# The order of VectorE's step and the engine that builds the bias tables, in a windowed attention with two feed-forward layers

## The chip, the cores and the metric

One core of a Trainium2 chip runs the whole program. The metric is the time of one execution on the device in microseconds, as the median of several runs. One execution of the kernel before was also profiled, and the rows below come from it.

## The reference

Attention over 2 batches, 8 heads, 768 positions and head size 64, with a mask and a bias that depends on the distance:

```python
rel = pos[:, None] - pos[None, :]
is_global = pos[None, :] < n_global                     # 8
is_local = (rel >= 0) & (rel < n_local)                 # 96
dist = np.where(is_global & ~is_local, n_local, np.abs(rel))
scores = scale * q @ k.T - slopes[h] * dist, masked by is_global | is_local
a = softmax(scores); attn_out = a @ v
```

Then a gated feed-forward layer (each position mixed with the one before it by `mu_k` and `mu_r`, `relu(xk @ w_k)**2 @ w_v` times `sigmoid(xr @ w_r)`), and a second one with a normalisation and a residual (512 to 2048 to 512). All is in 32-bit floats.

## The kernel before, in words

The program has two phases. The **attention** goes through 24 cells (3 blocks of 256 positions, 2 batches, 4 pairs of heads). Only the keys that a row can see are computed: 232 columns, which are 8 global ones, 96 before the block and 128 of the block. The **feed-forward** phase goes through 90 units of weights of 512 KB each, and TensorE is the engine that works there.

Each engine has its own instruction stream, written by hand as a software pipeline: in step i an engine does its share of cell i, and of cells i-1, i-2 and i-3. Semaphores are the only links. Line numbers are those of the kernel before.

- TensorE (`tensor`): scores of cell i (L444, 4 matmuls into PSUM banks that exist once, so it waits until all four maxima of cell i-1 are read, `top`), the weighted values of cell i-2 (L479), the transposes of the probabilities of cell i-1 (L459), the turned reciprocals of cell i-2, called the spread (L467).
- ScalarE (`scalar`): the copy of the turned reciprocals of cell i-3 (`scale_x`, L640), four exponentials of cell i (L627), the copy of half of the turned probabilities of cell i-1 (`pT`, L634). In steps 12, 15, 18, 21 it also makes a mix for the feed-forward phase (L661), in the step after each its upper half (L666), and in steps 14, 17 and 20 the upper half of one unit of weights (L646).
- VectorE (`vector`): x of cell i-3 (L806, waits for `scale_x`), then four bias-and-maximum instructions of cell i (L786: scores from PSUM plus the bias table, with the row's extreme), the reciprocal of cell i-1 (L792), the other half of `pT` of cell i-1 (L799), which waits for its transposes. In the steps named above it adds its part of the mix (L813) and the lower half (L818).
- GpSimd (`gpsimd`): the denominator of cell i (L400, waits for the four exponentials), then the copy that spreads the reciprocal of cell i-1 over 256 columns (L406). In the feed-forward phase it makes the lower half of every unit of weights (L412).

The bias of a head is one table of 128 x 232 in bf16, a multiple of a distance table. There are three distance tables: `dist_first` (first 128 rows of block 0), `dist` (second half of each block, "odd") and `dist_even` (first half of blocks 1 and 2), whose columns are those of `dist` in another order. For 8 heads that makes 24 tables. `TABLES` lists them in pairs; VectorE builds the first two pairs during the setup (`dve_setup`, at about 8 us), and one or two entries of `TABLES`, two instructions each (L773), at the end of each of the steps 0 to 4. The four copies that make `dist_even` (L922) stand at the end of step 1.

SyncE loads cells four ahead (L367, L371), and the first three units of weights after cells 8, 11 and 14 (L384).

Of the kernel before, what the change touches and what calls it, by code (L numbers as in the profile page):

```python
# [11 lines left out]
ALU = mybir.AluOpType  # L12
AX = mybir.AxisListType

P = 128
# [3 lines left out]
def windowed_attention_mlp(nc, q, k, v, qk_cells, v_cells, n_global, n_local, mu_k, mu_r, w_k, w_v, w_r, g_ln, w_ch1, w_ch2, out):  # L19
    B, H, S, D = q.shape  # L20
# [5 lines left out]
    G, L = 8, 96  # L26
# [9 lines left out]
    CELLS = NBLK * PAIRS  # L36
# [4 lines left out]
    with ExitStack() as ctx:  # L41
# [3 lines left out]
        def sem(name):  # L45
            return ctx.enter_context(nc.semaphore(name))
# [19 lines left out]
        def ab(name, shape, dt=F32):  # L66
            return att.enter_context(nc.sbuf_tensor(name, shape, dt))
# [8 lines left out]
        dist = ab("dist", [P, WG])  # L76
        dist_first, dist_even = ab("dist_first", [P, WG]), ab("dist_even", [P, WG])
# [4 lines left out]
        table = {kind: ab(f"table_{kind}", [P, H, WG], BF16) for kind in ("first", "odd", "even")}  # L82
# [33 lines left out]
            return a.rearrange("p b n -> p (b n)")  # L116


        pool_const, const, tab, om_done = (sem(n) for n in ("pool_const", "const", "tab", "om_done"))
        d_const, d_counts = sem("d_const"), sem("d_counts")  # L120
        d_qk, d_v = ([sem(f"{n}{slot}") for slot in range(4)] for n in ("d_qk", "d_v"))
        s_full, pv_done = ([sem(f"{n}{u}") for u in range(2)] for n in ("s_full", "pv_done"))
# [15 lines left out]


        POOL_IDENT, POOL_REL, POOL_COL, POOL_ALL = 2, 3, 4, 8  # L140
        C_DIST, C_EVEN, C_ALL = 21, 25, 30

# [19 lines left out]
        def spread_view(c):  # L164
            return bank[:, O_BANK[c % 2], HB:2 * HB]

        TABLES = [("first", 0), ("odd", 0), ("first", 1), ("odd", 1), ("first", 2), ("odd", 2), ("first", 3), ("odd", 3),
                  ("even", 0), ("even", 1), ("even", 2), ("even", 3)]

        def table_of(c, j):  # L170
            blk, _, hp = cell_at(c)
            kind = "odd" if j else "even" if blk else "first"
            return kind, hp
# [219 lines left out]
                load_unit(sp, u)  # L393


        def pool_den(po, c):
            po.wait_ge(probs_done, 4 * c + 4)
            if c >= 2:
                po.wait_ge(spread, c - 1)
            po.tensor_scalar(den[:, c % 2, :], total[:, c % 2, :], 1e-9, None, ALU.add).then_inc(den_done, 1)  # L400

        def pool_spread(po, c):
            po.wait_ge(recip_done, c + 1)
            if c >= 2:
                po.wait_ge(spread_full, c - 1)
            po.tensor_copy(recip[c % 2][:, :, :], den[:, c % 2, :].unsqueeze(2).broadcast_to([P, 4, D])).then_inc(spread, 1)  # L406

        def pool_weights(po, u):
            po.wait_ge(w_hi, u + 1)
            if u >= 2:  # L410
                po.wait_ge(unit, u - 1)
            po.tensor_tensor(wlo[u % 2][:, :], raw[u % NW][:, :], whi[u % NW].bitcast(F32), ALU.subtract).then_inc(w_lo, 1)  # L412

        def gpsimd(po):
            po.memset(ident[:, :], 0.0).then_inc(pool_const, 1)
            po.wait_ge(pool_const, 1)
            po.affine_select(out=ident[:, :], in_=ident[:, :], compare_op=ALU.not_equal, fill=1.0, base=0, pattern=[[-1, P]],
                             channel_multiplier=1).then_inc(pool_const, 1)
            po.iota(rel_i[:, :], pattern=[[-1, W]], base=L, channel_multiplier=1).then_inc(pool_const, 1)
            po.iota(col_i[:, :], pattern=[[1, P]], base=0, channel_multiplier=0).then_inc(pool_const, 1)  # L420
            for x in probs:
                po.memset(x[:, :, WG:2 * P], 0.0).then_inc(pool_const, 1)
            po.wait_ge(pool_const, POOL_ALL)
            for c in range(CELLS):
                pool_den(po, c)
                if c >= 1:
                    pool_spread(po, c - 1)
            pool_spread(po, CELLS - 1)
            po.wait_ge(spread, CELLS)
            pool_weights(po, 0)  # L430
            pool_weights(po, 1)
            branch(po, load_flag(po), general_pool)
            for u in range(2, NU):
                pool_weights(po, u)
# [332 lines left out]

        def dve_table(ve, n):
            kind, hp = TABLES[n]
            ve.wait_ge(const, C_EVEN if kind == "even" else C_DIST)  # L770
            d = {"first": dist_first, "odd": dist, "even": dist_even}[kind]
            for h in (2 * hp, 2 * hp + 1):
                ve.tensor_scalar(table[kind][:, h, :], d[:, :], -2.0 ** (-8.0 * (h + 1) / H) * D ** 0.5, None, ALU.mult).then_inc(tab, 1)  # L773

        def dve_maximum(ve, c):
            if c >= 2:
                ve.wait_ge(pT_full, 2 * (c - 1))
            else:
                ve.wait_ge(pool_const, POOL_ALL)
            for j in range(2):  # L780
                kind, hp = table_of(c, j)
                ve.wait_ge(tab, 2 * TABLES.index((kind, hp)) + 2)
                for u in range(2):
                    n = 2 * j + u
                    ve.wait_ge(s_full[u], 2 * c + j + 1)
                    ve.tensor_tensor_reduce(probs[2 * (c % 2) + j][:, u, 0:WG], score_view(j, u), table[kind][:, 2 * hp + u, :], -D ** -0.5, 3e38, ALU.add, ALU.min,  # L786
                                            ntop[:, c % 2, n:n + 1]).then_inc(top, 1)

        def dve_recip(ve, c):
            ve.wait_ge(den_done, c + 1)  # L790
            d = den[:, c % 2, :]
            ve.reciprocal(d, d).then_inc(recip_done, 1)  # L792

        def dve_pT(ve, c):
            ve.wait_ge(pT_full, 2 * c + 2)
            if c >= 2:
                for u in range(2):
                    ve.wait_ge(pv_done[u], c - 1)
            ve.tensor_copy(pT[2 * (c % 2) + 1][:, :, :, :], pT_view(1)).then_inc(pT_dve, 1)  # L799

        def dve_x(ve, c):
            blk, b, hp = cell_at(c)
            for u in range(2):
                ve.wait_ge(pv_done[u], c + 1)
            ve.wait_ge(scale_done, c + 1)
            ve.tensor_tensor(xT[:, hp, b, 1 + blk * HB:1 + (blk + 1) * HB], x_view(c), scale_x[:, :], ALU.mult).then_inc(xT_done, 1)  # L806
# [109 lines left out]
            dve_table(ve, 0)  # L916
            dve_table(ve, 1)

        def dve_even(ve):
            ve.wait_ge(const, C_DIST)  # L920
            for to, fr, w in ((0, G + L, P - L), (P - L, G, L), (P, 0, G), (P + G, G + P, L)):
                ve.tensor_copy(dist_even[:, to:to + w], dist[:, fr:fr + w]).then_inc(const, 1)  # L922

        def dve_flag(ve):
            for n, (x, op, bound) in enumerate(((n_glob, ALU.is_lt, 0.0), (n_glob, ALU.is_gt, float(G)), (n_loc, ALU.is_lt, 1.0), (n_loc, ALU.is_gt, float(L)))):
                ve.tensor_scalar(tests[:, n:n + 1], x[:, :], bound, None, op).then_inc(const, 1)
# [6 lines left out]
        def vector(ve):  # L933
            dve_setup(ve)
            for i in range(STEPS + 1):
                if 0 <= i - 3 < CELLS:
                    dve_x(ve, i - 3)
                if i < CELLS:
                    dve_maximum(ve, i)
                if 0 <= i - 1 < CELLS:  # L940
                    dve_recip(ve, i - 1)
                    dve_pT(ve, i - 1)
                if i in MIX_AT:
                    dve_mix(ve, 0, MIX_AT.index(i), 1)
                if i - 1 in MIX_AT:
                    dve_mix_lo(ve, 0, MIX_AT.index(i - 1), 1)
                for n in (2 + 2 * i, 3 + 2 * i):
                    if n < len(TABLES):
                        dve_table(ve, n)
                if i == 1:  # L950
                    dve_even(ve)
                elif i == 2:
                    dve_flag(ve)
                elif i == 6:
                    chosen = load_flag(ve)
            branch(ve, chosen, general_vector)
            for u in range(NU):
                kind, i, blk = UNITS[u]
                if kind != "y":
                    dve_evacuate(ve, u, 0)  # L960
                if kind in "krc":
                    dve_evacuate(ve, u, 1)
                if u in (0, 1):
                    dve_mix(ve, 0, 4 + 2 * u)
                    dve_mix_lo(ve, 0, 4 + 2 * u)
                if kind == "v" and blk + 1 < NBLK:
                    dve_mix(ve, blk + 1, 2 * i)
                    dve_mix_lo(ve, blk + 1, 2 * i)
                if u - 1 in V_LAST:
                    dve_centre(ve, V_LAST[u - 1], 0)  # L970
                if u - 2 in V_LAST:
                    dve_centre(ve, V_LAST[u - 2], 2)
                if kind == "c" and i in (1, 2):
                    dve_token_stats(ve, blk, 2 * i - 2)
                if kind == "c" and i == 4:
                    dve_std(ve, blk)
                if kind == "y" and i == YU - 1:
                    dve_out(ve, blk)
# [45 lines left out]
```

## Time and profile before

| what | value |
|---|---|
| median of 3 runs | 562.44 us (561.43 to 562.48) |
| the profiled execution | 561.04 us |
| its span in the trace | 559.2 us |
| TensorE busy | 529.4 us (95%) |
| VectorE busy | 224.5 us (40%) |
| ScalarE busy | 262.6 us (47%) |
| GpSimd busy | 205.3 us (37%) |
| TensorE's granted clock | 1.00 in all slices |

The span is the stretch from the first to the last recorded instruction; the time of the execution holds 1.8 us more around it. Busy time counts each engine's instructions, and a matmul's end is modelled, so a busy TensorE is not TensorE at its peak. Times in a timeline count from the span's start. In a row, the bracket gives the engine's idle time just before the instruction and what ended it. Instructions on one engine overlap a little: the next can start before the one ahead of it has ended.

### The profile page before, as it was taken

The numbers are of one execution on the slowest core, as the hardware profiler recorded it, in microseconds if no ns is written. First come the engines' busy times: TensorE is split into PE (matmuls) and PEld (weight loads), VectorE is DVE, ScalarE is ACT, GpSimd is POOL, SyncE is SP. The second block draws the span as 40 slices with busy tenths as digits, with TensorE's granted clock in tenths as the row PEclk, the third lists the DMA queues.
The fourth block names the chain that finished last, engine by engine and source line by source line (L and its number), as shares of the span: only waits on it lengthen the run. The fifth ranks groups of instructions, "written<-read, shape, count | busy, mean of one in ns | idle before, by whom it ended". The sixth has DMA issues, their size and how long they took to land.

```text
span 559.2 us, 7642 instructions
## 1 busy us (share of the span) xinstructions
PE 529.4 (95%) x2760; PEld 427.4 (76%) x2760; DVE 224.5 (40%) x551; ACT 262.6 (47%) x518; POOL 205.3 (37%) x138
## 2 busy tenths in 40 slices
PE   3999777799999999999999999999999999999997
PEld 2777665688887888888888878888888888888885
DVE  5866566564388403310026872232333103321002
ACT  3677777576467544532125775444324122443210
POOL 1211111435353353444444433433434443353431
PEclk9999999999999999999999999999999999999999
DMA  5355432133322322323234223223232234323211
GB/s 170 112 185 177 159 112 89 34 106 89 112 77 77 112 76 81 108 80 108 87 102 167 98 76 100 89 76 112 76 113 76 92 96 164 100 75 114 75 39 75
DMA packets 51735, 56.85 MB, mean 102 GB/s; under 512 B 4081, under 2 KB 40945, under 8 KB 51697
## 3 DMA queue, kind: packets, MB, share of 16 engines
q1 hardware_dynamic: 48096, 53.19, 30.5%
q10 hardware_dynamic: 3600, 3.16, 1.7%
q8 instruction: 23, 0.38, 0.3%
q14 instruction: 16, 0.12, 0.1%
HBM read 53.19 MB, written 3.15 MB: 101 GB/s over the span
## 4 chain that ended last, share of the span: by engine, by line
PE 82%; ACT 9%; issue 4%; DVE 3%; ACTq 0%; DVEq 0%
PE bank L525 14%; PE bank L580 8%; PE bank L512 8%; PE bank L514 8%; PE bank L579 8%; PE bank L583 8%; ACT probs L627 6%; PE bank L517 6%; PE bank L519 6%; PE bank L541 4%; PE bank L544 4%; PE bank L540 4%; PE bank L479 2%; ACT pT L634 2%; PE bank L562 1%
## 5 line engine op out<-in xcount | busy, mean ns | idle before, releaser
L412 POOL TENSOR_TENSOR wlo<-raw,whi 128x1024 fp32r<-128x1024 f32 x78 | 188.4, 2416 | 252.2 <-PE bank L525 143.0
L646 ACT ACTIVATE whi<-raw 128x1024 fp32r<-128x1024 f32 x78 | 82.3, 1056 | 90.3 <-PE bank L583 90.3
L844 DVE SCALAR_TENSOR_TENSOR up_lo<-bank,up_hi 128x512 fp32r<-128x512 f32 x48 | 33.2, 692 | 109.3 <-ACT up_hi L694 109.3
L512 PE MATMUL bank<-z_hi,whi 128*128 128x512 f32 x192 | 75.9, 396 | 0.0
L580 PE MATMUL bank<-whi,up_lo 128*128 128x512 f32 x192 | 75.8, 395 | 0.0
L579 PE MATMUL bank<-whi,up_hi 128*128 128x512 f32 x192 | 75.7, 394 | 0.0
L514 PE MATMUL bank<-z_lo,whi 128*128 128x512 f32 x192 | 75.7, 394 | 0.0
L583 PE MATMUL bank<-wlo,up_hi 128*128 128x512 f32 x192 | 75.6, 394 | 0.0
L694 ACT ACTIVATE up_hi<-bank 128x512 fp32r<-128x512 f32 x48 | 28.6, 597 | 75.1 <-PE bank L525 75.1
L627 ACT ACTIVATE probs<-probs,ntop 128x232 f32<-128x232 f32 x96 | 45.7, 477 | 28.9 <-DVE ntop L786 28.9
L517 PE MATMUL bank<-up_lo,whi 128*128 128x512 f32 x144 | 57.0, 396 | 0.9 <-DVE x_f L853 0.9
L519 PE MATMUL bank<-up_lo,whi 128*128 128x512 f32 x144 | 56.8, 394 | 0.0
L877 DVE SCALAR_TENSOR_TENSOR x_tok<-bank,rstd,x_tok 128x512 f32<-128x512 f32 x12 | 9.0, 751 | 109.2 <-PE bank L583 109.2
L525 PE MATMUL bank<-z_hi,wlo 128*128 128x512 f32 x192 | 52.4, 395 | 0.0
L579 PEld LDWEIGHTS bank<-whi,up_hi 128*128 128x128 f32 x192 | 36.1, 188 | 8.5
L525 PEld LDWEIGHTS bank<-z_hi,wlo 128*128 128x128 f32 x192 | 36.1, 188 | 8.4
L583 PEld LDWEIGHTS bank<-wlo,up_hi 128*128 128x128 f32 x192 | 36.1, 188 | 8.4
L512 PEld LDWEIGHTS bank<-z_hi,whi 128*128 128x128 f32 x192 | 36.1, 188 | 8.4
L580 PEld LDWEIGHTS bank<-whi,up_lo 128*128 128x128 f32 x192 | 36.1, 188 | 8.3
L514 PEld LDWEIGHTS bank<-z_lo,whi 128*128 128x128 f32 x192 | 36.1, 188 | 8.3
L444 PE MATMUL bank<-qk_cell 64*128 64x232 f32 x192 | 27.4, 405 | 14.9 <-DVE ntop L786 9.7
L525 PE MATMUL bank<-up_lo,wlo 128*128 128x512 f32 x144 | 39.4, 396 | 0.0
(96 smaller groups left out, 748.4 us busy)
## 6 DMA issues: line engine op xcount, KB each, us to landing
raw<-in_moe_w_ch SPq DMA_DIRECT2D x48, 512.0 KB, 3.5
qk_cell<-in_qk_cells SPq DMA_DIRECT2D x24, 308.0 KB, 3.3
raw<-in_moe_w_k SPq DMA_DIRECT2D x12, 512.0 KB, 3.4
raw<-in_moe_w_v SPq DMA_DIRECT2D x12, 512.0 KB, 3.8
v_cell<-in_v_cells SPq DMA_DIRECT2D x24, 192.0 KB, 2.4
raw<-in_moe_w_r SPq DMA_DIRECT2D x6, 512.0 KB, 3.6
out<-x_tok ACTq DMA_DIRECT2D x12, 256.0 KB, 2.4
counts_i<-in_n_global ACTq DMA_DIRECT2D x1, 1.0 KB, 4.3
```

Source lines behind the costliest of these rows:

```text
L412: po.tensor_tensor(wlo[u % 2][:, :], raw[u % NW][:, :], whi[u % NW].bitcast(F32), ALU.subtract).then_inc(w_lo, 1)
L512: pe.matmul(o, hi[:, a], z_hi[:, c, :], start=c == 0, stop=False, skip_group_check=True)
L514: pe.matmul(o, hi[:, a], z_lo[:, c, :], start=False, stop=False, skip_group_check=True)
L517: pe.matmul(o, hi[:, a], xm_hi[:, n, :], start=c == 0, stop=False, skip_group_check=True)
L519: pe.matmul(o, hi[:, a], xm_lo[:, n, :], start=False, stop=False, skip_group_check=True)
L525: ins = pe.matmul(o, lo[:, a], x, start=False, stop=c == C - 1, skip_group_check=True)
L579: pe.matmul(o, up_hi[:, f, ts], hi[:, w], start=f == 0, stop=False, skip_group_check=True)
L580: pe.matmul(o, up_lo[:, f, ts], hi[:, w], start=False, stop=False, skip_group_check=True)
L583: ins = pe.matmul(o, up_hi[:, f, ts], lo[:, w], start=False, stop=end, skip_group_check=True)
L627: ac.activation(p_u, p_u, ACT.Exp, bias=ntop[:, c % 2, n:n + 1], scale=-1.0, accum_out=total[:, c % 2, n:n + 1]).then_inc(probs_done, 1)
L646: ac.activation(whi[u % NW], raw[u % NW][:, :], ACT.Copy).then_inc(w_hi, 1)
L844: ve.scalar_tensor_tensor(up_lo[:, tile, :], g_bank(use), 0.0, up_hi[:, tile, :].bitcast(F32), ALU.max, ALU.subtract).then_inc(up_lo_done, 1)
```

## The change

VectorE's step is written in another order: the four maxima of cell i and the reciprocal of cell i-1 come first, x of cell i-3 after them, and then the copy of `pT`. VectorE builds only the first two entries of `TABLES` (two heads of `first`, two of `odd`, four instructions). The other ten entries, 20 instructions, and the four copies of `dist_even` move to GpSimd: four entries ahead of its first denominator, two behind the denominator of cell 0, `dist_even` behind that of cell 1, and one entry behind each of those of cells 2 to 5, each time ahead of the spreading copy. Two semaphores are new, `tab_pool` and `even`.

```diff
@@
+        def pool_table(po, n):
+            kind, hp = TABLES[n]
+            if kind == "even":
+                po.wait_ge(even, 4)
+            else:
+                po.wait_ge(const, C_DIST)
+            d = {"first": dist_first, "odd": dist, "even": dist_even}[kind]
+            for h in (2 * hp, 2 * hp + 1):
+                po.tensor_scalar(table[kind][:, h, :], d[:, :], table_scale(h), None, ALU.mult).then_inc(tab_pool, 1)
+
+        def pool_even(po):
+            for to, fr, w in ((0, G + L, P - L), (P - L, G, L), (P, 0, G), (P + G, G + P, L)):
+                po.tensor_copy(dist_even[:, to:to + w], dist[:, fr:fr + w]).then_inc(even, 1)
@@
             po.wait_ge(pool_const, POOL_ALL)
+            for n in range(2, 6):
+                pool_table(po, n)
             for c in range(CELLS):
                 pool_den(po, c)
+                if c == 0:
+                    pool_table(po, 6)
+                    pool_table(po, 7)
+                elif c == 1:
+                    pool_even(po)
+                elif c < 6:
+                    pool_table(po, c + 6)
                 if c >= 1:
                     pool_spread(po, c - 1)
@@
             for j in range(2):
                 kind, hp = table_of(c, j)
-                ve.wait_ge(tab, 2 * TABLES.index((kind, hp)) + 2)
+                n = TABLES.index((kind, hp))
+                if n < 2:
+                    ve.wait_ge(tab, 2 * n + 2)
+                else:
+                    ve.wait_ge(tab_pool, 2 * n - 2)
@@
             for i in range(STEPS + 1):
-                if 0 <= i - 3 < CELLS:
-                    dve_x(ve, i - 3)
                 if i < CELLS:
                     dve_maximum(ve, i)
                 if 0 <= i - 1 < CELLS:
                     dve_recip(ve, i - 1)
+                if 0 <= i - 3 < CELLS:
+                    dve_x(ve, i - 3)
+                if 0 <= i - 1 < CELLS:
                     dve_pT(ve, i - 1)
                 if i in MIX_AT:
                     dve_mix(ve, 0, MIX_AT.index(i), 1)
                 if i - 1 in MIX_AT:
                     dve_mix_lo(ve, 0, MIX_AT.index(i - 1), 1)
-                for n in (2 + 2 * i, 3 + 2 * i):
-                    if n < len(TABLES):
-                        dve_table(ve, n)
-                if i == 1:
-                    dve_even(ve)
-                elif i == 2:
+                if i == 2:
                     dve_flag(ve)
```

The first place is VectorE from the end of step 8 into step 9. An ISA row that writes `probs` is one bias-and-maximum instruction, and the ISA row behind it reads its accumulator into `ntop`. Before:

```order
L786 ISA ntop 128x1
L792 RECIPROCAL den<-den 128x4
L799 COPY pT<-bank 128x512
L806 TENSOR_TENSOR xT<-bank,scale_x 128x256
L786 ISA probs,ntop<-bank,table_even 128x232
L786 ISA ntop 128x1
```

And with the change:

```order
L816 ISA ntop 128x1
L822 RECIPROCAL den<-den 128x4
L836 TENSOR_TENSOR xT<-bank,scale_x 128x256
L829 COPY pT<-bank 128x512
L816 ISA probs,ntop<-bank,table_even 128x232
L816 ISA ntop 128x1
```

The multiplication that writes `xT` stood ahead of the maxima of its step, behind the copy of `pT` of the step before; now it stands between the reciprocal and the copy of `pT`, and the maxima follow that copy at once.

The second place is GpSimd from the end of its setup to the first spreading copy. Before:

```order
L419 IOTA rel_i 128x224
L420 IOTA col_i 128x128
L422 MEMSET probs 128x2x24 x4
L400 TENSOR_SCALAR den<-total 128x4 x2
L406 COPY recip<-den 128x256
```

With the change:

```order
L407 TENSOR_SCALAR table_odd<-dist 128x232 x2
L407 TENSOR_SCALAR table_first<-dist_first 128x232 x2
L407 TENSOR_SCALAR table_odd<-dist 128x232 x2
L417 TENSOR_SCALAR den<-total 128x4
L407 TENSOR_SCALAR table_first<-dist_first 128x232 x2
L407 TENSOR_SCALAR table_odd<-dist 128x232 x2
L417 TENSOR_SCALAR den<-total 128x4
L411 COPY dist_even<-dist 128x32
L411 COPY dist_even<-dist 128x96
L411 COPY dist_even<-dist 128x8
L411 COPY dist_even<-dist 128x96
L423 COPY recip<-den 128x256
```

Two denominators stood ahead of the first spreading copy; now 12 table instructions and four copies stand there as well.

## Rows read from the trace of the kernel before

**Rows 1.** Busy time by stretch, feed-forward phase: stretch, its length, busy time and count by engine, clock

```profile
109.18:559.20 450.02, 445.86 (x1946) 361.37 (x1945) 152.38 (x224) 188.18 (x267) 186.03 (x77) 1.00 0.30 95
```

**Rows 2.** Timeline, step 10 into 11: start, length, engine, line, instruction, idle time before it

```profile
45.94 1.09 PE L459 MATMUL bank<-ident,probs 128*128 128x128 f32 x8
...
46.87 0.38 PE L467 MATMUL bank<-ident,recip 128*128 128x128 f32 x2
...
47.07 0.69 DVE L799 COPY pT<-bank 128x512 f32<-128x512 f32 x1
...
47.18 1.05 PE L444 MATMUL bank<-qk_cell 64*128 64x232 f32 x8
...
47.84 0.57 ACT L634 ACTIVATE pT<-bank 128x512 f32<-128x512 f32 x1
...
48.32 0.37 ACT L640 ACTIVATE scale_x<-bank 128x256 f32<-128x256 f32 x1
...
48.56 1.10 PE L479 MATMUL bank<-pT,v_cell 104*64 104x128 f32 x16 [0.33 <-ACT pT L634]
48.82 0.43 DVE L806 TENSOR_TENSOR xT<-bank,scale_x 128x256 f32<-128x256 f32 x1 [1.05 <-ACT scale_x L640]
49.16 0.39 DVE L786 CUSTOM_DVE_ANT_0 probs<-bank,table_even 128x232 f32<-128x232 f32 x1
...
49.59 0.49 ACT L627 ACTIVATE probs<-probs,ntop 128x232 f32<-128x232 f32 x1 [0.90 <-DVE ntop L786]
49.59 1.10 PE L459 MATMUL bank<-ident,probs 128*128 128x128 f32 x8
```

**Rows 3.** The same timeline, step 12, in which a mix is made

```profile
53.24 0.49 ACT L627 ACTIVATE probs<-probs,ntop 128x232 f32<-128x232 f32 x1 [0.91 <-DVE ntop L786]
...
55.62 0.71 ACT L661 ACTIVATE x_f<-xT,omk 128x512 f32<-128x512 f32 x1
...
56.36 0.75 DVE L813 SCALAR_TENSOR_TENSOR x_f<-xT,muk,x_f 128x512 f32<-128x512 f32 x1 [1.30 <-ACT x_f L661]
...
57.03 0.42 DVE L806 TENSOR_TENSOR xT<-bank,scale_x 128x256 f32<-128x256 f32 x1
...
57.80 0.49 ACT L627 ACTIVATE probs<-probs,ntop 128x232 f32<-128x232 f32 x1 [1.20 <-DVE ntop L786]
```

**Rows 4.** The same timeline, step 14, with a unit of weights

```profile
62.20 0.49 ACT L627 ACTIVATE probs<-probs,ntop 128x232 f32<-128x232 f32 x1 [1.14 <-DVE ntop L786]
...
64.58 1.04 ACT L646 ACTIVATE whi<-raw 128x1024 fp32r<-128x1024 f32 x1
...
65.53 0.36 ACT L640 ACTIVATE scale_x<-bank 128x256 f32<-128x256 f32 x1
...
66.02 0.43 DVE L806 TENSOR_TENSOR xT<-bank,scale_x 128x256 f32<-128x256 f32 x1 [2.23 <-PE bank L479]
...
66.80 0.49 ACT L627 ACTIVATE probs<-probs,ntop 128x232 f32<-128x232 f32 x1 [0.91 <-DVE ntop L786]
```

**Rows 5.** The same timeline, TensorE: transposes of cell 1, spread of cell 0, transposes of cell 11

```profile
16.56 1.09 PE L459 MATMUL bank<-ident,probs 128*128 128x128 f32 x8
...
17.49 0.38 PE L467 MATMUL bank<-ident,recip 128*128 128x128 f32 x2
...
53.24 1.09 PE L459 MATMUL bank<-ident,probs 128*128 128x128 f32 x8
```

**Rows 6.** VectorE's tables: length in ns (least, median, most), first and last start in us

```profile
L773 DVE TENSOR_SCALAR table_first<-dist_first x8: 271/273/280, 8.2 to 18.5; 128x232 bf16<-128x232 f32 x8
```

**Rows 7.** GpSimd in the attention, the same view: denominators and spreading copies

```profile
L400 POOL TENSOR_SCALAR den<-total x24: 220/220/393, 11.6 to 104.9; 128x4 f32<-128x4 f32 x24
...
L406 POOL COPY recip<-den x24: 396/396/509, 14.6 to 106.3; 128x256 f32<-128x256 f32 x24
```

**Rows 8.** Timeline: the denominator that ran beside VectorE's tables, GpSimd

```profile
18.60 0.39 POOL L400 TENSOR_SCALAR den<-total 128x4 f32<-128x4 f32 x1 [3.64 <-ACT probs L627]
```

**Rows 9.** The page's costliest groups: GpSimd's lower halves, count, busy us, mean ns

```profile
L412 POOL TENSOR_TENSOR wlo<-raw,whi 128x1024 fp32r<-128x1024 f32 x78 | 188.4, 2416 | 252.2 <-PE bank L525 143.0
```

More of the change, by code:

```diff
@@ L116, in flat @@
             return a.rearrange("p b n -> p (b n)")
-        pool_const, const, tab, om_done = (sem(n) for n in ("pool_const", "const", "tab", "om_done"))
+        pool_const, const, tab, tab_pool, even, om_done = (sem(n) for n in ("pool_const", "const", "tab", "tab_pool", "even", "om_done"))
         d_const, d_counts = sem("d_const"), sem("d_counts")
@@ L140, in windowed_attention_mlp @@
         POOL_IDENT, POOL_REL, POOL_COL, POOL_ALL = 2, 3, 4, 8
-        C_DIST, C_EVEN, C_ALL = 21, 25, 30
+        C_DIST, C_ALL = 21, 26
         S_BANK, P_BANK, O_BANK = (0, 1, 2, 3), (4, 5), (6, 7)
@@ L168, in windowed_attention_mlp, with table_scale @@
                   ("even", 0), ("even", 1), ("even", 2), ("even", 3)]
+        def table_scale(h):
+            return -2.0 ** (-8.0 * (h + 1) / H) * D ** 0.5
         def table_of(c, j):
@@ L769, in dve_table @@
             kind, hp = TABLES[n]
-            ve.wait_ge(const, C_EVEN if kind == "even" else C_DIST)
-            d = {"first": dist_first, "odd": dist, "even": dist_even}[kind]
+            ve.wait_ge(const, C_DIST)
+            d = {"first": dist_first, "odd": dist}[kind]
             for h in (2 * hp, 2 * hp + 1):
-                ve.tensor_scalar(table[kind][:, h, :], d[:, :], -2.0 ** (-8.0 * (h + 1) / H) * D ** 0.5, None, ALU.mult).then_inc(tab, 1)
+                ve.tensor_scalar(table[kind][:, h, :], d[:, :], table_scale(h), None, ALU.mult).then_inc(tab, 1)
         def dve_maximum(ve, c):
@@ L917, in dve_setup @@
             dve_table(ve, 1)
[L919 to L922, printed above, removed]
         def dve_flag(ve):
```

## The prediction, made before the changed kernel ran

> **What bounds the kernel now.** I read the trace in this order: busy time by stretch, who waited for whom, and then the timeline of three kinds of steps. By stretch, the feed-forward phase is 450.0 us long and TensorE is busy for 445.9 of them [rows 1]. It gets nothing from this change and it starts when the attention ends, so whatever the attention gives back comes off the end as it is.
>
> In the attention nobody is full. In a plain step (3.65 us, transposes at 45.94 to transposes at 49.59) the chain closes like this [rows 2]: the exponentials wait 0.90 us for the maxima, the maxima stand behind the multiplication for x on VectorE (48.82), that waited 1.05 us for ScalarE's `scale_x` (48.32), and `scale_x` is behind the exponentials and the `pT` copy of the step before. So VectorE idles, with the scores long there (TensorE began them at 47.18), only because x stands first. TensorE has the least room: 0.93 us transposes, 0.31 spread, then scores, then 0.33 of idle time until `pT` is copied, then 1.03 weighted values [rows 2].
>
> In a step with a mix (4.56 us) the chain is exponentials, `pT`, ScalarE's mix, VectorE's mix, x, maxima [rows 3]. In a step with a unit of weights (4.60 us) x waits even longer, 2.23 us, and the exponentials 0.91 [rows 4].
>
> **The order of the step, plain steps.** With the maxima first, the loop through `scale_x` and x is open: x needs `scale_x` of its own step, but nothing of that step needs x (TensorE wants it a step later). What is left is ScalarE, 2.38 us from the first exponential to the end of `pT` (53.24 to 55.62, [rows 3]) and under 0.37 of `scale_x`, 2.75 in all; VectorE, four maxima of at most 0.39, a copy of 0.69 and x of 0.43, under 2.7; and TensorE [rows 2]. TensorE becomes the bound: 0.93 + 0.31 + 1.03 and the scores. How long the scores hold it when nothing waits is shown nowhere, since a wait always follows. Their group is 1.05 long, an upper bound. The transposes' group of 1.09 lets the next start 0.16 before its end, the weighted one of 1.10 lets it 0.07 before; so 0.89 to 0.98, and I take 0.93. The step is 3.20 us, with 3.16 and 3.32 as its ends.
>
> From the transposes of cell 1 (16.56) to those of cell 11 (53.24) there are 10 steps in 36.68 us [rows 5]. At 3.20 they take 32.0: **4.7 us less** (5.1 to 3.5). VectorE's tables get no term of their own: 20 instructions of 0.27 [rows 6] are at most 5.4 us, spread over five steps in most of which VectorE idled a microsecond for x; the 10 steps are only 0.2 us longer than 10 x 3.65, and without the tables TensorE's 3.20 holds in all of them.
>
> There is a second piece. Now the exponentials of cell 12 begin together with the transposes of cell 11 (both 53.24, [rows 3, 5]). With the change the maxima follow the `pT` copy at once. That copy starts 1.13 after the transposes (47.07 against 45.94), holds VectorE for up to 0.69, and the first maximum is read by ScalarE 0.43 later (49.16 to 49.59) [rows 2]: 2.25 us after one group of transposes, so about 1.0 ahead of the next. **1.0 us less** where the mixes begin.
>
> **Steps 12 to 22.** Four have a mix and four its lower half. There VectorE's part waits for ScalarE's, which is behind the exponentials, and the maxima of the next step are behind VectorE's part: this wait stays. Only x goes out of the chain, 57.03 to the maxima, that is 0.77 to the exponentials less the 0.43 of above, 0.34 [rows 3]. 8 x 0.34 = **2.7 us less**. Three have a unit of weights: VectorE has nothing to do there that waits for ScalarE, so the maxima are early and ScalarE runs without a gap: 2.38 to 64.58, 0.95 to 65.53, 0.3 for `scale_x`, 3.65 instead of 4.60 [rows 4]. 3 x 0.95 = **2.9 us less**. TensorE's 3.2 is under all of these.
>
> **Tables on GpSimd.** The price of one 128 x 232 multiplication there is not in the trace. From below it is bounded by 0.40, the copy of 128 x 256 [rows 7]; from above by 0.77, the 0.22 of a denominator [rows 7] and 232 elements at the rate of the two-input subtraction, 2416 ns for 1024 [rows 9]. It reads one tensor, as the copy does: I take 0.42. The queue: the distance tables are there at 8.2 us [rows 6]. Eight instructions (the second cell's maxima are the first that need any), the denominator of cell 0, four instructions, that of cell 1, four turning copies (0.25 each, between 0.22 and 0.40), then the spreading copy that TensorE wants at 17.49 [rows 5]. Sum: 8.2 + 12 x 0.42 + 2 x 0.22 + 1.0 + 0.4 = 15.1. It fits with 2.4 us to spare; the limit is 0.62 per table. For cells 2 to 5, two tables (0.84) before the spreading copy: TensorE reaches the spread some 2.0 us (weighted values 1.03, transposes 0.93) after the `pT` before, and 0.22 + 0.84 + 0.4 is 1.5. So the tables on GpSimd cost **0**, covered by its idle time.
>
> But GpSimd's first tables start at 8.2 us together with VectorE's own four, and those are in the chain of the start. Beside VectorE's tables one denominator took 0.39 instead of 0.22 [rows 7, 8], so the two engines get in each other's way; in that row GpSimd lost and VectorE did not. I take **0.4 us more**: VectorE waits for one table of GpSimd. The ends are 0 (as in that row) and 1.3 (it waits for one at each of three gaps). The Trainium skill (SBUF — State Buffer, § Who interferes with whom) says that such an instruction of VectorE and any of GpSimd exclude each other for a whole instruction, and that the one that starts first blocks the other; the row of the denominator agrees, and by that rule alone the 1.3 would be possible.
>
> The same skill (GPSIMD Engine Reference, § 4.1 Engine selection) speaks against the move: elementwise work belongs on VectorE, two-input work being about twice as slow on GpSimd and one-input work about as fast. The rows agree as far as they go: 2416 ns for a subtraction of 1024 columns, 0.40 us for a copy of 256 [rows 7, 9].
>
> Loads: SyncE's and ScalarE's queues get nothing new, and the cells are loaded four ahead. The end of the attention (last exponentials to first weights) keeps its order and I leave its length as it is.
>
> **Sum.** 4.7 + 1.0 + 2.7 + 2.9 - 0.4 = 10.9 us less. The profiled execution took 561.04, so 550.1; it lay 1.4 below the median of 562.44, and against that I expect **551.5**.
>
> **Rivals.**
> 1. *VectorE and GpSimd take turns at the start.* Three of VectorE's four tables wait for one of GpSimd's, 1.3 instead of 0.4: 10.0 less, 552.4. For it: the 0.39. Against it: VectorE's tables of that kind took 280 ns at most against a median of 273 [rows 6]. By the skill's rule of above, this is how it comes out if GpSimd starts first.
> 2. *The spread is late.* At 0.77 per table, 12 of them are 1.8 us more than at the limit of 0.62: TensorE waits at the first spread. 9.1 less, 553.3. For it: the two-input rate; against it: the copy.
> 3. *TensorE's step doesn't shrink.* If the scores and what is around them hold it for what they do now (0.33 idle time hidden in another wait, as when the `pT` copy of VectorE comes late), the 4.7 falls to 0.2, what ten steps are over 3.65, and the 1.0 goes: 5.4 less, 557.0. For it: TensorE is at 91% of such a step; against it: the idle time ends with ScalarE's `pT`, which now comes earlier.
> 4. *Slower: a table costs GpSimd far more.* GpSimd has not written bf16 in this trace. Above 0.62 each 0.1 us per table costs 1.2 us at the start; above 1.29 (two tables, 0.22 and 0.4 fill 3.20) the four steps of cells 2 to 5 stretch too, by two tables each. Both eat up the 10.9 at about 1.4 us per table; at 2 us the kernel is some 11 us slower, 573. It is 3.5 times what the copy shows. Every denominator is behind tables in GpSimd's queue, VectorE's reciprocal waits for that, and `pT` stands behind the reciprocal.
>
> **Chances.** The forecast (9.9 to 12.0 less) 0.60; rival 1 0.12; rival 2 0.08; rival 3 0.12; rival 4, slower, 0.04; the rest, 0.04, is a small net gain or nothing. Faster by over 0.2% (1.1 us, about what a measurement of this kernel can tell from no change) 0.94, within 0.02, slower 0.04. The range: all small terms on the good side, 3.16 and no cost at the start, give 11.8 less and with the scatter of the runs 549.8; on the other side rivals 1 and 2 together with 3.32 give 562.44 - 6.9 = 555.5.
>
> **What would show it.** Right: in plain steps the transposes start 3.2 us apart and TensorE has no idle time before the weighted values; x begins after the maxima and waits for nothing that matters; mix steps of 4.2 and 4.1 us, weights steps of 3.65; GpSimd's tables near 0.42 and the first spread at TensorE not waiting; the feed-forward phase still 450 us, beginning near 98.5 instead of 109.2. Wrong: exponentials that wait for anything but TensorE's pace in plain steps, VectorE's first four tables stretched by over a microsecond, or a denominator that starts microseconds after its exponentials.

## The result, and the profile after

The changed kernel took 553.91 us (median of 4 runs, 553.09 to 554.76) against 562.2 (median of 4, 561.43 to 562.48): 8.3 us less, a ratio of 0.9855 with a 95% interval of 0.9833 to 0.9876. The forecast was 551.5, with a range of 549.8 to 555.5. The profiled execution took 553.26, and its span is 8.0 us shorter than that of before. The profile page's line on the span:

```profile
span 551.2 us, 7642 instructions
```

The feed-forward phase, in the view of busy time by stretch, has the length that it had [rows 1], and it begins at 101.18 instead of 109.18. So all 8.0 us come from the attention:

```profile
101.18:551.20 450.02, 445.87 (x1946) 360.93 (x1945) 152.59 (x224) 188.20 (x267) 185.36 (x77) 1.00 0.31 95
```

Timeline of the changed kernel, a plain step (start, length, engine, line, instruction, idle time before it), the stretch that answers to [rows 2]:

```profile
45.14 1.10 PE L485 MATMUL bank<-ident,probs 128*128 128x128 f32 x8
...
45.33 0.39 DVE L836 TENSOR_TENSOR xT<-bank,scale_x 128x256 f32<-128x256 f32 x1
...
46.07 0.38 PE L493 MATMUL bank<-ident,recip 128*128 128x128 f32 x2
...
46.27 0.69 DVE L829 COPY pT<-bank 128x512 f32<-128x512 f32 x1 [0.55 <-PE bank L485]
...
46.38 1.05 PE L470 MATMUL bank<-qk_cell 64*128 64x232 f32 x8
...
46.78 0.37 ACT L666 ACTIVATE scale_x<-bank 128x256 f32<-128x256 f32 x1
47.22 0.40 DVE L816 CUSTOM_DVE_ANT_0 probs<-bank,table_even 128x232 f32<-128x232 f32 x1 [0.25 <-PE bank L470]
...
47.37 1.10 PE L505 MATMUL bank<-pT,v_cell 104*64 104x128 f32 x16
...
48.40 1.09 PE L485 MATMUL bank<-ident,probs 128*128 128x128 f32 x8
```

The transposes are 3.26 us apart instead of 3.65, and TensorE's groups follow each other: 0.93, 0.31, 0.99 (46.38 to 47.37), 1.03. No row of TensorE has an idle bracket. The multiplication for x (45.33) begins without a wait behind the maxima and the reciprocal, and nobody waits for it; `scale_x` of the next step (46.78) is no longer in anybody's way. VectorE's maxima (47.22) now wait 0.25 us for the scores, that is, for TensorE.

The step with a mix, timeline, which answers to [rows 3]:

```profile
50.91 0.49 ACT L653 ACTIVATE probs<-probs,ntop 128x232 f32<-128x232 f32 x1 [0.51 <-DVE ntop L816]
...
53.30 0.71 ACT L687 ACTIVATE x_f<-xT,omk 128x512 f32<-128x512 f32 x1
...
54.04 0.75 DVE L843 SCALAR_TENSOR_TENSOR x_f<-xT,muk,x_f 128x512 f32<-128x512 f32 x1 [0.56 <-ACT x_f L687]
54.71 0.39 DVE L816 CUSTOM_DVE_ANT_0 probs<-bank,table_even 128x232 f32<-128x232 f32 x1
...
55.14 0.49 ACT L653 ACTIVATE probs<-probs,ntop 128x232 f32<-128x232 f32 x1 [0.87 <-DVE ntop L816]
```

4.23 us instead of 4.56. Behind VectorE's part of the mix (54.04) come the maxima at once (54.71); x is gone from between them, and the wait for ScalarE's part stays. The step with weights, which answers to [rows 4], 3.58 us (59.22 to 62.80) instead of 4.60:

```profile
61.59 1.04 ACT L672 ACTIVATE whi<-raw 128x1024 fp32r<-128x1024 f32 x1
...
62.54 0.36 ACT L666 ACTIVATE scale_x<-bank 128x256 f32<-128x256 f32 x1
62.80 0.48 ACT L653 ACTIVATE probs<-probs,ntop 128x232 f32<-128x232 f32 x1
```

ScalarE goes from the weights to `scale_x` and to the exponentials with no idle time.

What did not come out as forecast is at the start. GpSimd's tables, by line (lengths in ns: least, median, most; first and last start):

```profile
L407 POOL TENSOR_SCALAR table_even<-dist_even x8: 787/790/793, 20.3 to 31.3; 128x232 bf16<-128x232 f32 x8
L407 POOL TENSOR_SCALAR table_first<-dist_first x6: 782/784/928, 8.4 to 15.9; 128x232 bf16<-128x232 f32 x6
```

and the timeline from the first of them:

```profile
8.26 0.66 DVE L799 TENSOR_SCALAR table_first<-dist_first 128x232 bf16<-128x232 f32 x2
8.41 1.68 POOL L407 TENSOR_SCALAR table_first<-dist_first 128x232 bf16<-128x232 f32 x2 [5.99 <-DVE dist_first L945]
```

The three pairs of GpSimd's tables behind this one, with no table of VectorE beside them, are 1.54 us long and start 1.51 us apart, so one table stands for 0.76 in the queue, not 0.42. VectorE's own two pairs took 0.66 (8.26) and 0.63 beside them instead of 0.46. The first denominator, the reciprocal that waits for it, and the first spread:

```profile
14.69 0.23 POOL L417 TENSOR_SCALAR den<-total 128x4 f32<-128x4 f32 x1
14.95 0.18 DVE L822 RECIPROCAL den<-den 128x4 f32<-128x4 f32 x1 [1.31 <-POOL den L417]
...
17.58 1.10 PE L485 MATMUL bank<-ident,probs 128*128 128x128 f32 x8
...
19.44 0.40 POOL L423 COPY recip<-den 128x256 f32<-128x256 f32 x1
...
19.90 0.44 PE L493 MATMUL bank<-ident,recip 128*128 128x128 f32 x2 [1.22 <-POOL recip L423]
...
22.28 1.09 PE L485 MATMUL bank<-ident,probs 128*128 128x128 f32 x8
```

And from the timeline of the kernel before, the transposes of cell 2:

```profile
20.17 1.09 PE L459 MATMUL bank<-ident,probs 128*128 128x128 f32 x8
```

The denominator of cell 0 ran at 14.69 with VectorE's reciprocal waiting 1.31 us for it (and `pT` behind it); that of cell 1 held up the next reciprocal as long. What counts is the spreading copy. GpSimd's queue runs from its first table (8.41) to the end of that copy (19.84) with no recorded wait, and TensorE's first spread starts at 19.90 where it started at 17.49 [rows 5]. The transposes of cell 2 come behind it, 2.1 us later than before. From there on the plain steps are 3.26 us.

The transposes of cell 1 started 1.0 us late too (17.58 against 16.56, [rows 5]), but that did not set the time. In two other executions with the same start, those of "GpSimd's price" and "The change once more" below, they started at 16.80 and 16.38, and the first spread still came at 19.86 and 19.91. The scores ahead of these transposes (L470 here) were 1.92 us long in this execution and 1.26 and 1.05 in the others; the runs do not show why.

### The profile page after: what moved, and what is told of

Its sections match the earlier page's. It is cut to its first block, busy times and chain, and to the rows that moved or that the text cites. A ratio compares the mean times of both kernels' runs of the same rounds, so it can differ in the third digit from the quotient of the medians.

```text
span 551.2 us, 7642 instructions
## 1 busy us (share of the span) xinstructions
PE 529.2 (96%) x2760; PEld 426.8 (77%) x2760; DVE 221.5 (40%) x527; ACT 262.5 (48%) x518; POOL 221.1 (40%) x162
## 4 chain that ended last, share of the span: by engine, by line
PE 87%; ACT 6%; issue 3%; DVE 2%; POOL 0%; DVEq 0%; ACTq 0%
PE bank L551 14%; PE bank L606 8%; PE bank L538 8%; PE bank L605 8%; PE bank L540 8%; PE bank L609 8%; PE bank L543 6%; PE bank L545 6%; PE bank L567 4%; PE bank L570 4%; PE bank L566 4%; ACT probs L653 3%; PE bank L505 2%; PE bank L470 2%; PE bank L485 2%
## 5 line engine op out<-in xcount | busy, mean ns | idle before, releaser
L470 PE MATMUL bank<-qk_cell 64*128 64x232 f32 x192 | 27.9, 412 | 10.5 <-DVE ntop L816 5.4
```

Source lines behind the costliest of these rows:

```text
L470: pe.matmul(score_view(j, u), qk_cell[c % 4][head, j * P:(j + 1) * P], qk_cell[c % 4][head, HB + j * P:HB + j * P + WG], start=True, stop=True
```

## The experiments

Each kernel was run beside the kernel before on the same chip. "The change" is the changed kernel. The diffs are shortened: waits, helpers and counts that follow from the lines shown are left out.

### The order without the tables

```diff
             po.wait_ge(pool_const, POOL_ALL)
-            for n in range(2, 6):
-                pool_table(po, n)
             for c in range(CELLS):
                 pool_den(po, c)
-                if c == 0:
-                    pool_table(po, 6)
-                    pool_table(po, 7)
-                elif c == 1:
-                    pool_even(po)
-                elif c < 6:
-                    pool_table(po, c + 6)
@@ def vector(ve):
+                for n in (2 + 2 * i, 3 + 2 * i):
+                    if n < len(TABLES):
+                        dve_table(ve, n)
+                if i == 1:
+                    dve_even(ve)
```

> The changed kernel with its new order in VectorE's step, but all 24 tables and the turn of the columns on VectorE again, where they stood before. Theory A (GpSimd's table takes 0.75 us from start to start, 12 of them stand ahead of the first spread, and that put the start of the attention back by 2.1 us, while VectorE's own tables are nearly free in the new order): the transposes of cell 2 start near 20.2 us as before the change, not at 22.3, the plain steps stay 3.25, and the kernel is 9.0 to 9.6 us faster than the one before, so faster than the change by about 1. Rival B (most of the gain comes from the tables leaving VectorE): VectorE's tables stretch steps 0 to 4 and the gain is 5 or less. Rival C (the start is late for a reason that has nothing to do with the tables, such as TensorE's clock): the transposes of cell 2 still start near 22.3 and the gain is 7 to 7.5.

551.27 us (median of 5), ratio 0.982 (0.9806 to 0.9835). Theory A holds in its mechanism, and its size was too small: the gain is 10.8 us by the medians and 10.1 by the ratio (9.7 in span between the profiled executions), where 9.0 to 9.6 was expected. TensorE's rows at the start, timeline:

```profile
16.37 1.09 PE L476 MATMUL bank<-ident,probs 128*128 128x128 f32 x8
...
20.20 1.09 PE L476 MATMUL bank<-ident,probs 128*128 128x128 f32 x8
```

Transposes of cell 2 at 20.20, 2.1 us earlier than with the change; the feed-forward phase begins at 99.39, 9.8 us earlier than before and 1.8 earlier than with the change. VectorE's tables cost a little in the new order: two of the first five steps are 3.35 and 3.52 us instead of 3.26.

### The tables without the order

```diff
             for i in range(STEPS + 1):
+                if 0 <= i - 3 < CELLS:
+                    dve_x(ve, i - 3)
                 if i < CELLS:
                     dve_maximum(ve, i)
                 if 0 <= i - 1 < CELLS:
                     dve_recip(ve, i - 1)
-                if 0 <= i - 3 < CELLS:
-                    dve_x(ve, i - 3)
```

> The kernel before with only the tables and the turn of the columns on GpSimd, x first in VectorE's step. Theory A: the start comes out about 2 us late by the transposes of cell 2 and VectorE's relief in steps 1 to 4 gives some of it back: between 0.3 faster and 2 slower than before, about 0.5 us slower; plain steps stay at 3.65 us. Rival B (the tables carry the gain): 3 us or more faster.

563.65 us (median of 11), ratio 1.0024 (1.0015 to 1.0033): slower than before, by 1.4 us (1.6 by the medians). Later plain steps are 3.65, as before. At the start the same thing happens as with the change, and worse. TensorE's rows, timeline:

```profile
16.58 1.09 PE L485 MATMUL bank<-ident,probs 128*128 128x128 f32 x8
...
19.84 0.44 PE L493 MATMUL bank<-ident,recip 128*128 128x128 f32 x2 [2.17 <-POOL recip L423]
...
21.19 1.79 PE L505 MATMUL bank<-pT,v_cell 104*64 104x128 f32 x16
...
22.91 1.97 PE L485 MATMUL bank<-ident,probs 128*128 128x128 f32 x8
```

TensorE waits 2.17 us for the first spread and comes to the transposes of cell 2 at 22.91, 2.7 us later than before. Part of this is TensorE's clock: in the stretch from 22 to 24 us it was granted 0.50, and the weighted values at 21.19 and the transposes at 22.91 are 1.79 and 1.97 long where they are 1.10 and 1.09 before. Nine of the eleven runs have a mean granted clock of 0.996 or 0.997 (563.57 to 563.79); the two at 0.999 took 562.30 and 562.42, where the runs of the kernel before at 0.999 lie at 561.5 to 562.1. By these times the late spread costs about 0.4 us as such and another 1.3 by the clock that falls after it. The runs at 0.999 have no trace, so this split is argued and not shown. The mean clock is no price by itself either: the kernel before also has runs at 0.996 and 0.997, and they are only 0.4 us longer than its runs at 0.999.

The two halves of the change have opposite signs: the order is worth 10 to 11 us by itself (562.09 to 551.27), the tables cost 1.4 to 1.6 alone, and 2 on top of the order (551.2 against 553.1 to 553.3, all at a granted clock of 1.000).

### GpSimd's price

Single instructions were added to the change in GpSimd's idle time, with results that nobody reads:

```diff
+            if c == 7:
+                po.tensor_scalar(scr32[:, 0, :], dist[:, :], 0.5, None, ALU.mult)
+            elif c == 8:
+                po.tensor_scalar(scr16[:, 0, :], dist[:, :], 0.5, None, ALU.mult)
+            elif c == 9:
+                po.tensor_copy(scr32[:, 1, :], dist[:, :])
+                po.tensor_copy(scr16[:, 1, :], dist[:, :])
+            elif c == 10:
+                po.tensor_scalar(scr16[:, 2, 0:P - 12], dist[:, 0:P - 12], 0.5, None, ALU.mult)
+            elif c == 11:
+                po.tensor_tensor(scr16[:, 3, :], dist[:, :], dist_even[:, :], ALU.mult)
```

> The changed kernel with single GpSimd instructions added in idle time behind the spreads of cells 7 to 11: a multiplication 128x232 from 32 to 32 bits, the same to bf16, a copy 128x232 to 32 bits and one to bf16, a multiplication of 116 columns to bf16, and a product of two tensors of 232 columns to bf16. Theory A1 (the multiplication by a constant is itself slow on GpSimd, 2.5 ns per column whatever the type): 0.78 for both types of result, 0.50 for 116 columns, and 0.37 for both copies. Rival A2 (the bf16 result costs): 0.40 for the multiplication to 32 bits, 0.78 to bf16, and the copy to bf16 near 0.78 too. Rival A3 (VectorE's work beside it costs): values between these that differ from run to run.

GpSimd's groups of this run, by line and shape (count, busy us and mean ns, idle time before):

```profile
L418 POOL TENSOR_SCALAR scr<-dist 128x232 bf16<-128x232 f32 x1 | 0.8, 793 | 0.0
L416 POOL TENSOR_SCALAR scr<-dist 128x232 f32<-128x232 f32 x1 | 0.8, 792 | 0.0
L425 POOL TENSOR_TENSOR scr<-dist,dist_even 128x232 bf16<-128x232 f32 x1 | 0.7, 674 | 0.0
L423 POOL TENSOR_SCALAR scr<-dist 128x116 bf16<-128x116 f32 x1 | 0.5, 502 | 0.0
L420 POOL COPY scr<-dist 128x232 f32<-128x232 f32 x1 | 0.4, 382 | 0.0
L421 POOL CAST scr<-dist 128x232 bf16<-128x232 f32 x1 | 0.4, 379 | 0.0
```

A1, in all of its numbers. The type of the result costs nothing (793 against 792, 379 against 382). The multiplication by a constant has 2.5 ns per column ((793 - 502) / 116), where the copy of the same tensor takes half the time in all. A product of two tensors of the same shape is even a little cheaper, 674. The tables of the change itself, of the same shape, were priced the same in the first 20 us and behind them (784 and 790 in the median), so it is the instruction's own price and not that of its neighbours. Each shape ran once in this run.

### Tables split between the two

```diff
-            for n in range(2, 6):
-                pool_table(po, n)
             for c in range(CELLS):
                 pool_den(po, c)
-                if c == 0:
-                    pool_table(po, 6)
-                    pool_table(po, 7)
-                elif c == 1:
+                if c == 1:
                     pool_even(po)
-                elif c < 6:
+                elif 2 <= c < 6:
                     pool_table(po, c + 6)
@@ def vector(ve):
+                for n in (2 + 2 * i, 3 + 2 * i):
+                    if n < 8:
+                        dve_table(ve, n)
```

> The new order, VectorE makes all tables of the first block (12 more instructions, at the ends of steps 0 to 2 as before), GpSimd only the turn of the columns and the even tables, behind the denominators of cells 1 to 5. Theory A: nothing stands ahead of the first denominator and the first spread on GpSimd but four small copies, so the start is that of the kernel before (transposes of cell 2 near 20.2) and the even tables are free: 9 to 10 us faster than before, level with the order alone or up to 0.5 better. Rival C: still 2 us late at the start, 7.5 faster. Rival D (GpSimd's even tables of 1.5 us behind each denominator hold up the spreads of cells 1 to 4): TensorE waits for the spread in steps 3 to 6 and the gain is under 8.

552.14 us (median of 5, 551.02 to 553.8), ratio 0.982 (0.9802 to 0.9838), as the order alone. The transposes of cell 2 start at 20.21, as theory A says, and the fastest runs (551.02, 551.06) equal those of the order alone (551.12). The even tables are not quite free. A pair of them and VectorE's tables met, timeline:

```profile
18.69 0.64 DVE L792 TENSOR_SCALAR table_first<-dist_first 128x232 bf16<-128x232 f32 x2
18.78 1.84 POOL L404 TENSOR_SCALAR table_even<-dist_even 128x232 bf16<-128x232 f32 x2
```

1.84 us instead of 1.55 on one side and 0.64 instead of 0.46 on the other. In this execution the transposes of cell 3 came 4.25 us after those of cell 2, where it was 3.35 with the order alone. Of these 0.9 us the two stretched pairs of VectorE make some 0.35; the `pT` copy ahead of them had started 0.58 later (18.08 against 17.50), behind transposes of cell 1 at 16.95 and not 16.37, and that is not put down to the tables. One run at a granted clock of 1.000 took 552.14, 1.1 above the two fastest, and has no trace.

### GpSimd held until VectorE has its own tables

```diff
             po.wait_ge(pool_const, POOL_ALL)
+            po.wait_ge(tab, 4)
             for n in range(2, 6):
                 pool_table(po, n)
```

> The changed kernel, with GpSimd's first tables held until VectorE has made its own four. Theory A (the number of tables ahead of the first denominator and the first spread sets the start, the collision of the two engines at 8.3 us does not): VectorE's two pairs take 0.46 each again instead of 0.66 and 0.63, the first exponential is 0.4 us earlier, but GpSimd starts 0.7 us later and the transposes of cell 2 start at 22.3 to 23.0, as late or later: 0 to 0.7 us slower than the change. Rival G (the collision sets the start): the transposes of cell 2 start 0.4 us earlier, near 21.9, and the kernel is 0.4 us faster.

555.49 us (median of 4), ratio 0.9873 (0.9858 to 0.9888), against 0.9846 (0.9832 to 0.9859) for the change on the same chip. Those medians mix two clocks (below, under the change once more). At a granted clock of 1.000 it took 553.95 in the one run that had it, and the change 553.08 to 553.26, so some 0.8 slower, just outside the 0 to 0.7 of theory A. Rival G is out. The timeline:

```profile
15.47 0.23 POOL L417 TENSOR_SCALAR den<-total 128x4 f32<-128x4 f32 x1
...
20.69 0.44 PE L494 MATMUL bank<-ident,recip 128*128 128x128 f32 x2 [2.47 <-POOL recip L423]
```

The denominator comes at 15.47 and not at 14.69, and the first spread at TensorE at 20.69 and not at 19.90. The transposes of cell 2 started at 24.48, later than the 22.3 to 23.0 of theory A: 0.8 us of that is the spread, and the rest goes with TensorE's clock, which was granted 0.50 from 22 to 24 us in this execution. The first exponential was 0.4 us earlier (9.47 against 9.81 to 9.83) and that bought nothing: at the start GpSimd's queue is the longest chain, so what the collision costs VectorE is hidden and what GpSimd starts later is not.

### The change once more

> The changed kernel itself once more, beside the two others, to have its runs with their granted clocks on the same chip. Its five earlier times lie in two groups, 553.1 to 553.3 at a granted clock of 1.000 and 554.6 to 554.8 at 0.996 or 0.997. Theory E (in some runs TensorE works some 3.5 us at 1.2 GHz where the attention ends, after a wait of 1.7 us, as the profile of the split tables shows at 97 to 101 us): again two groups, 1.4 to 1.7 us apart, the higher one with clocks of 0.996 to 0.997. Rival F (scatter as in any run): times spread evenly within 1 us, with no link to the clock.

Five runs: 553.08, 553.12 and 553.26 at a granted clock of 1.000, 554.57 and 554.76 at 0.997. That is theory E's two groups, 1.5 us apart, but the profiled execution (554.76) shows another place. Busy time by stretch of 1 us (stretch, length, busy us of TensorE, its weight loads, VectorE, ScalarE, GpSimd, then the granted clock and what the DMA moved):

```profile
18.00:19.00 1.00, 0.00 (x0) 0.00 (x0) 0.25 (x2) 0.55 (x2) 0.86 (x4) 1.00 0.89 214
19.00:20.00 1.00, 0.09 (x1) 0.09 (x2) 0.97 (x8) 0.00 (x0) 0.86 (x4) 1.00 0.58 222
...
22.00:23.00 1.00, 1.00 (x14) 1.00 (x12) 0.97 (x6) 1.00 (x7) 0.32 (x1) 0.50 0.00 0
```

TensorE waited 2.44 us for the first spread (0.09 us busy from 19 to 20), and then worked at a granted clock of 0.50, the 1.2 GHz level, until after 24. Its transposes of cell 2 started at 23.54, 1.3 us later than in the execution at a clock of 1.000. The tables alone had it after 2.17 us of idle time, the kernel with the hold after 2.47, both at this place. The run of the split tables had it at the end of the attention, after TensorE had waited 1.73 us (to 96.32) for `pT`:

```profile
98.00:99.00 1.00, 1.00 (x7) 1.00 (x6) 0.00 (x0) 0.60 (x1) 1.00 (x1) 0.50 0.00 0
```

But the length of the wait does not decide it. The first profiled execution of the change idled 1.22 us at the first spread, that of "GpSimd's price" 1.97, and both kept a clock of 1.00. At the end of the attention seven profiled executions idled 1.73 to 2.06 us, the kernel before among them, and kept it too. The timelines of "GpSimd's price" and of the kernel before:

```profile
19.86 0.44 PE L508 MATMUL bank<-ident,recip 128*128 128x128 f32 x2 [1.97 <-POOL recip L437]
```

```profile
105.48 1.10 PE L479 MATMUL bank<-pT,v_cell 104*64 104x128 f32 x16 [2.06 <-ACT pT L634]
```

### The mixes behind the maxima

The prediction said of the steps with a mix that their wait stays. This version takes it away, on top of the order alone:

```diff
                 if 0 <= i - 3 < CELLS:
                     dve_x(ve, i - 3)
+                if i - 1 in MIX_AT:
+                    dve_mix(ve, 0, MIX_AT.index(i - 1), 1)
+                if i - 2 in MIX_AT:
+                    dve_mix_lo(ve, 0, MIX_AT.index(i - 2), 1)
                 if 0 <= i - 1 < CELLS:
                     dve_pT(ve, i - 1)
-                if i in MIX_AT:
-                    dve_mix(ve, 0, MIX_AT.index(i), 1)
-                if i - 1 in MIX_AT:
-                    dve_mix_lo(ve, 0, MIX_AT.index(i - 1), 1)
```

> All tables on VectorE and the new order, as in the run of the order alone; besides, VectorE's part of a mix and its lower half each stand one step later, behind the maxima and x of that step. Theory H (in steps with a mix the maxima wait behind VectorE's part, which waits for ScalarE's part, and this is all that keeps these steps at 4.23 and 4.07 us): they fall to 3.3 us (ScalarE's own work: 2.4 to the end of pT, 0.6 for the mix, 0.3 for scale_x; TensorE 3.25), steps with weights stay at 3.6, and the kernel is 8 x 0.85 = 6.5 to 7 us faster than the order alone, 544.3 to 545.5. Rival I (the weighted values and transposes behind pT bound these steps anyway): 3.9 us or more per step, 2 us or less faster than the order alone.

544.22 us (median of 5, 543.87 to 544.8), ratio 0.9682 (0.9669 to 0.9695): 7.0 us faster than the order alone, and faster than both kernels. Theory H holds. Its timeline in steps 12 and 13:

```profile
49.15 0.49 ACT L644 ACTIVATE probs<-probs,ntop 128x232 f32<-128x232 f32 x1 [0.51 <-DVE ntop L805]
...
51.96 0.40 DVE L805 CUSTOM_DVE_ANT_0 probs<-bank,table_even 128x232 f32<-128x232 f32 x1 [0.25 <-PE bank L461]
...
52.41 0.49 ACT L644 ACTIVATE probs<-probs,ntop 128x232 f32<-128x232 f32 x1
...
53.34 0.40 DVE L825 TENSOR_TENSOR xT<-bank,scale_x 128x256 f32<-128x256 f32 x1
...
53.65 0.74 DVE L832 SCALAR_TENSOR_TENSOR x_f<-xT,muk,x_f 128x512 f32<-128x512 f32 x1
...
55.66 0.49 ACT L644 ACTIVATE probs<-probs,ntop 128x232 f32<-128x232 f32 x1
```

The exponentials of cells 12, 13 and 14 start at 49.15, 52.41 and 55.66, 3.26 and 3.25 us apart, TensorE's pace, in place of 4.23 and 4.07. VectorE's mix (53.65) stands behind the maxima and x and has no idle time before it. In the steps with weights the exponentials stay 3.57 to 3.60 us apart, as expected.

## Why the prediction was right, and where it was not

**The order of the step, plain steps: right, a little mis-sized.** x left the loop, TensorE became the bound, and its idle time before the weighted values went. The step is 3.26 and not 3.20: the scores hold TensorE for 0.99, between the 0.93 taken and the 1.05 named as the upper end. Over the nine steps from cell 2 to cell 11 (29.37 us) that is 0.6 us of the forecast.

**The lead at the first mix: right, 0.7 instead of 1.0.** The exponentials of cell 12 start at 50.91, the transposes of cell 11 at 51.65. The prediction had the maxima follow the `pT` copy at once; they wait 0.25 us for the scores (47.22), and that makes the difference.

**Steps 12 to 22: right.** 4.23, 4.07 and 3.58 against forecast steps of 4.22, 4.06 and 3.65. From the exponentials of cell 12 to the feed-forward phase the time went from 55.94 to 50.27, 5.7 us less where 5.6 was forecast, the unchanged end in it.

**Tables on GpSimd: this term failed.** It was taken as 0 and covered, at 0.42 us per table with 0.62 as the limit. A table costs 0.76 in the queue, so the cover was gone, and cell 2 came 2.1 us late. The error was the choice between the bounds: the copy was taken as the nearest row because it reads one tensor too, but on this engine a multiplication by a constant is not priced as a copy. The upper bound, 0.77, hit the price by luck: it was made with the rate of a two-input subtraction, and a two-input product of this shape took only 0.67.

Rival 2 has this mechanism (the spread is late at TensorE), and its 9.1 less is 553.3, where the change measured 553.9 in the median, and 553.1 to 553.3 where the clock held. The run with the order alone confirms the size: its transposes of cell 2 are 2.1 us earlier. The measured time lies in the stated range because the range's slow end was built from rivals 1 and 2; the forecast itself was 2.4 us too low.

By the runs' numbers a table costs 0.76 us on GpSimd against 0.27 on VectorE [rows 6]. The Trainium skill's warning (GPSIMD Engine Reference, § 4.1 Engine selection) that elementwise work belongs on VectorE was to the point. Its remark there that one-input work is about as fast on GpSimd fits the copy (0.38) and not this multiplication (0.79); the measurement decides.

**VectorE and GpSimd at the start: right in kind, without effect.** VectorE's first exponential came 0.4 us late (9.81 against 9.40), exactly the term taken, but it is not in the sum: the run with GpSimd held shows that GpSimd's queue was the longer chain. The Trainium skill (SBUF — State Buffer, § Who interferes with whom) has the two engines excluding each other for whole instructions. The rows agree that both sides get longer (a pair took 0.66 for 0.46 and 1.68 for 1.54), but not by a whole instruction: VectorE lost 0.2 us per pair while GpSimd's tables are 0.78 each alone. The measurement decides.

In numbers, against the profiled executions: forecast 10.9 less, measured 7.8 in time and 8.0 in span. Of the difference of 2.9 in span 2.1 is at the start (cell 2 was forecast where it had been and came 2.1 late), 0.6 TensorE's step and 0.26 the lead, with 0.1 back in the late steps. The median lies 0.65 above the profiled execution, since two of its four runs have a granted clock of 0.996 and 0.997; the prediction had no term for that.

**Rivals 1, 3 and 4** did not happen: VectorE's start was 0.4 us late and not 1.3, plain steps shrank, and a table was 0.76 and not 1.4 us. Still, the tables' half alone is slower than the kernel before (1.0024).

## What to carry to other kernels

In a software pipeline read which instruction an engine's step waits for first and who needs what stands behind it: moving one multiplication of 0.4 us behind the work that others wait for was worth 10 to 11 us, and moving the mixes in the same way another 7.0. An idle engine is not free room if what it is given stands ahead of an instruction that the loop waits for; count the instructions ahead of that one, times the price of that very operation on that engine. Where a price lies between bounds, and the cover ends between them too, the sum should be made with the dearer one.

## What the hardware showed that was not expected

- GpSimd multiplies a tensor by a constant at 2.5 ns per column (0.79 us for 232), whatever the type of the result; a copy or cast of the same tensor takes 0.38 us, a product of two tensors 0.67.
- In four executions TensorE idled 1.73, 2.17, 2.44 and 2.47 us and its granted clock then went to 0.50 for some 3 to 3.5 us; each such stretch cost 1.3 to 1.6 us, so such a wait can be paid twice. In others it idled 1.22 to 2.06 us and kept its clock. Why the same program has it in some executions and not in others was not settled.
- Tables made on VectorE and GpSimd at the same time took 0.63 to 0.66 us a pair instead of 0.46 on VectorE and 1.68 and 1.84 instead of 1.54 to 1.55 on GpSimd, where the first of the pair was 0.93 and 0.96 long instead of 0.78. Some pairs of GpSimd with no table of VectorE beside them are 1.66, with the single table still 0.78 or 0.79 long.
